# The second MLP in two phases a super, with a seven-product output layer and a one-instruction gate

**Profiler page.** How to read it: one execution, slowest core, us unless ns; L and a number is a source line. 1 busy time by engine, 2 the same in 40 slices (tenths; PEclk the granted TensorE clock), 3 DMA queues, 4 the chain that set the end, 5 groups by cost and what they waited for, 6 DMA issues and landing times.

```text
span 808.2 us, 12677 instructions
## 1 busy us (share of the span) xinstructions
PE 800.6 (99%) x4988; PEld 712.7 (88%) x4988; DVE 498.5 (62%) x721; ACT 385.2 (48%) x603; POOL 148.1 (18%) x211
## 2 busy tenths in 40 slices
PE   7999999999999999999999999999999999999998
PEld 6999999988888888888889989989988998998996
DVE  6866665655445545335646777767666566766664
ACT  4544433433334333433435566565555456556553
POOL 2432244403340431304420101210000000000000
PEclk9999999999999999999999999999999999999999
DMA  7653365434342443327664363478433258424202
GB/s 261 215 166 110 112 207 199 147 107 160 124 166 79 138 136 118 118 91 261 243 222 160 125 251 133 166 269 360 169 136 138 91 216 331 169 97 178 92 0 79
DMA packets 42619, 132.17 MB, mean 164 GB/s; under 512 B 7104, under 2 KB 11968, under 8 KB 42560
## 3 DMA queue, kind: packets, MB, share of 16 engines
q1 hardware_dynamic: 30288, 84.17, 29.3%
q0 software_dynamic: 12128, 46.93, 16.8%
q10 hardware_dynamic: 144, 0.26, 0.1%
HBM read 91.49 MB, written 35.91 MB: 158 GB/s over the span
## 4 chain that ended last, share of the span: by engine, by line
PE 98%; DVE 1%; DMA 0%; ACT 0%; issue 0%; DVEq 0%
PE psum L1158 8%; PE psum L1157 8%; PE psum L1301 8%; PE psum L1302 8%; PE psum L1156 8%; PE psum L1300 8%; PE psum L1143 8%; PE psum L1144 8%; PE psum L1145 8%; PE psum L1280 7%; PE psum L1278 7%; PE psum L1279 7%; PE psum L1100 1%; PE psum L1066 1%; PE psum L1132 1%; PE psum L1133 1%
## 5 line engine op out<-in xcount | busy, mean ns | idle before, releaser
L828 DVE TENSOR_TENSOR pool_words<-psum,pool_words 128x512 f32<-128x512 f32 (+1 forms) x80 | 50.6, 632 | 112.7 <-ACT pool_words L580 112.7
L1158 PE MATMUL psum<-g_hi,w_lo 128*128 128x512 f32 (+1 forms) x320 | 117.5, 367 | 0.0
L1157 PE MATMUL psum<-g_lo,w_hi 128*128 128x512 f32 (+1 forms) x320 | 117.5, 367 | 0.0
L1156 PE MATMUL psum<-g_hi,w_hi 128*128 128x512 f32 (+1 forms) x320 | 117.5, 367 | 0.0
L1143 PE MATMUL psum<-x_hi,w_hi 128*128 128x512 f32 (+1 forms) x300 | 111.9, 373 | 0.0
L1145 PE MATMUL psum<-x_hi,w_lo 128*128 128x512 f32 (+1 forms) x300 | 110.2, 367 | 0.0
L1144 PE MATMUL psum<-x_lo,w_hi 128*128 128x512 f32 (+1 forms) x300 | 110.2, 367 | 0.0
L580 ACT ACTIVATE pool_words<-psum 128x512 f32<-128x512 f32 (+1 forms) x80 | 44.3, 553 | 134.3 <-PE psum L1145 126.4
L1280 PE MATMUL psum<-w_hi,w_lo 128*128 128x384 f32 x288 | 96.5, 335 | 0.0
L1278 PE MATMUL psum<-w_hi 128*128 128x384 f32 x288 | 96.5, 335 | 0.0
L1279 PE MATMUL psum<-w_lo,w_hi 128*128 128x384 f32 x288 | 96.4, 335 | 0.0
(11 more groups left out here) (122 smaller groups left out, 1508.6 us busy)
## 6 DMA issues: line engine op xcount, KB each, us to landing
w_hi<-s_hi SPq DMA_DIRECT2D x24, 896.0 KB, 5.0
w_lo<-s_lo SPq DMA_DIRECT2D x24, 896.0 KB, 7.0
w_hi<-t_hi SPq DMA_DIRECT2D x18, 384.0 KB, 5.5
w_lo<-t_lo SPq DMA_DIRECT2D x18, 384.0 KB, 6.6
pool_words<-w_out POOLq DMA_DIRECT2D x26, 256.0 KB, 4.1
pool_words<-qT SPq DMA_DIRECT2D x18, 256.0 KB, 4.2
pool_words<-v SPq DMA_DIRECT2D x18, 256.0 KB, 4.4
pool_words<-w POOLq DMA_DIRECT2D x18, 256.0 KB, 3.7
```

The source lines that it names most:

```text
L1156: pe.matmul(ps, w_hi[:, 1, cols], g_hi[:, s, here], start=f == 0, stop=False)
L1157: pe.matmul(ps, w_hi[:, 1, cols], g_lo[:, s, here], start=False, stop=False)
L1158: mm = pe.matmul(ps, w_lo[:, 1, cols], g_hi[:, s, here], start=False, stop=f == FT - 1)
```

**Timings so far.**

| | before |
|---|---|
| median of 3 runs | 810.87 us |
| the profiled execution's own time | 810.03 us |
| its span | 808.2 us |
| matmul engine (PE) busy | 800.6 us (99%) |
| weight loads (PEld) busy | 712.7 us (88%) |
| VectorE (DVE) busy | 498.5 us (62%) |
| ScalarE (ACT) busy | 385.2 us (48%) |
| GpSimd (POOL) busy | 148.1 us (18%) |
| share of PE in the chain that ended last | 98% |
| granted clock of the matmul engine | 1.0 |
| moved by DMA | 132.17 MB, mean 164 GB/s |

**Computes.**

```python
# q, k, v: (4, 8, 576, 64); w_in: (512, 2048), w_out: (2048, 512); all float32
attn = softmax(q_c @ k_c.T / 8) @ v_c        # inside chunks of 64 positions
x = attn.transpose(0, 2, 1, 3).reshape(2304, 512)
h = x @ w_in;   g = h - tanh(h);             y = g @ w_out      # first MLP
h = y @ w2_in;  g = h * tanh(log1p(exp(h))); out = g @ w2_out   # second MLP (Mish)
```

**Modification.**

- Each super's second MLP is now two phases: all eight pairs' products, then the whole output layer. The gated blocks of a super stay in SBUF between them.
- The output layer is seven products too (order M1, M5, M2, M7, M3, M6, M4), each in four units (28 units a super). A unit is 12 matmuls of 384 columns. Weights are now the stationary operand and tokens the moving one, so the output comes out transposed and is turned on the host.
- The sums of gated blocks: one on VectorE (t1), three on GpSimd (t2, t3, t4), 768 wide.
- The weight sums that are made in the first MLP and kept in HBM are now those of w_out; they are loaded in 14 halves a super (two transfers of 512 KB each) through a ring of four. Those of w_in are made again in each super: raw blocks are loaded, added by GpSimd, and split by ScalarE and VectorE.
- The gate is one ACT.Mish over 768 columns. C21 is copied by VectorE. The products of consecutive pairs alternate between two pairs of PSUM banks.

```diff
-RUN_TRIPLES = {pair: 11 if pair >= ALL_PAIRS - OUT_TILES else 12 for pair in range(FIRST_RUN, ALL_PAIRS)}
+OUT_ORDER = (M1, M5, M2, M7, M3, M6, M4)
+OUT_BANKS = {M1: 0, M6: 0, M2: 2, M7: 4, M4: 4, M5: 6, M3: 6}
+QUADS = PAIRS // 2
+UNITS = 7 * QUADS
+HALVES = 14
...
             # GpSimd
+            def t2(s, q):
+                pool.wait_ge(unit_lo_done, UNITS * s + QUADS + q + 1)
+                pool.wait_ge(gate_done, 2 * (PAIRS * s + 2 * q + 2))
+                b12, b22 = home(0, q)[:, 1, :], home(1, q)[:, 1, :]
+                pool.tensor_tensor(b12, b22, b12, ALU.subtract).then_inc(t_done, 1)
...
+            for s in range(SUPERS):
+                for j in range(PAIRS):
+                    if s == 0 and j >= 2:
+                        store_step(EARLY_STEPS + j - 2)
+                    if 2 <= j + 1 < PAIRS:
+                        add_in(PAIRS * s + j + 1)
...
+                if s + 1 < SUPERS:
+                    add_in(PAIRS * (s + 1))
+                for q in range(QUADS):
+                    t2(s, q)
+                for q in range(QUADS):
+                    t3(s, q)
+                for q in range(QUADS):
+                    t4(s, q)
...
             # SyncE
+            def load_half(s, h):
+                if h >= 4:
+                    sp.wait_ge(unit_used, 2 * (UNITS * s + 2 * (h - 4) + 2))
...
+                sp.dma_start(w_hi[:, 1, r * words:(r + 1) * words].bitcast(f32), s_hi[b, :, at:at + words]).then_inc(half_loaded[r], 16)
+                sp.dma_start(w_lo[:, 1, r * words:(r + 1) * words].bitcast(f32), s_lo[b, :, at:at + words]).then_inc(half_loaded[r], 16)
...
+                for h in range(4, HALVES):
+                    load_half(s, h)
+                    if more and h - 4 < 7:
+                        sp.wait_ge(product_ready, 7 * (n + PAIRS))
+                        load_tokens(s + 1, RUN_ORDER[h - 4])
...
             # ScalarE
-            def u_exp(u):
...
-            def inverse(u):
...
+            def gate(n, i):
+                act.wait_ge(sums_taken, 4 * n + 3 + i)
+                words = home(i, n % PAIRS // 2)[:, :, n % 2 * HALF_TOKENS:(n % 2 + 1) * HALF_TOKENS]
+                act.activation(words, words, ACT.Mish).then_inc(gate_done, 1)
...
+                for j in range(PAIRS):
+                    n = PAIRS * s + j
+                    keep_part(n, M1)
+                    if j == PAIRS - 1:
+                        unit_hi(UNITS * s)
+                    elif j > 0:
+                        gate(n - 1, 0)
+                    keep_part(n, M6)
+                    keep_part(n, M5)
+                    if s == 0 and j > 0:
+                        step_hi(EARLY_STEPS + j - 1)
+                    if 2 <= j + 1 < PAIRS:
+                        in_hi(n + 1, 1)
+                        in_hi(n + 1, 2)
+                    if j == PAIRS - 1:
+                        gate(n - 1, 0)
+                        unit_hi(UNITS * s + 1)
+                    if j > 0:
+                        gate(n - 1, 1)
+                    if j + 2 < PAIRS:
+                        in_hi(n + 2, 0)
+                more, after = s + 1 < SUPERS, PAIRS * (s + 1)
+                gate(after - 1, 0)
+                gate(after - 1, 1)
+                for at in range(2, UNITS):
+                    unit_hi(UNITS * s + at)
...
             # VectorE
-            def clamp(u):
...
-            def square_term(u):
...
-            def gate_ratio(u):
...
-            def gate_product(u):
...
+                for at in range(2, UNITS):
+                    unit_lo(UNITS * s + at)
...
+                    if at == 25:
...
+                        out_sum(s, M6, third_sum, 4, out_words[0, 1], 1)
+                        out_sum(s, M6, second_sum, 4, out_words[1, 1], 3)
+                last_sum(s, 0)
+                last_sum(s, 1)
...
             # TensorE
-            def y2(u, j):
...
+            def out_unit(u):
+                s, k, q = u // UNITS, u % UNITS // QUADS, u % QUADS
+                i = OUT_ORDER[k]
+                pe.wait_ge(unit_lo_done, u + 1)
+                if q % 2 == 0:
+                    h = 2 * k + q // 2
+                    pe.wait_ge(half_loaded[half_at(h)], half_loads(s, h))
...
+                for d in range(2):
+                    ps = out_ps(i)[:, d, :]
+                    for h in range(2):
...
+                        pe.matmul(ps, a_hi, u_hi[:, cols], start=first, stop=False, skip_group_check=shared)
+                        pe.matmul(ps, a_hi, u_lo[:, cols], start=False, stop=False, skip_group_check=shared)
+                        mm = pe.matmul(ps, a_lo, u_hi[:, cols], start=False, stop=end, skip_group_check=shared)
+                    mm.then_inc(unit_used, 1)
...
+            y1(GROUPS - 1, FT - 3)
             y1(GROUPS - 1, FT - 2)
             y1(GROUPS - 1, FT - 1)
+            for s in range(SUPERS):
+                for j in range(PAIRS):
+                    for i in RUN_ORDER:
+                        product(PAIRS * s + j, i)
+                for at in range(UNITS):
+                    out_unit(UNITS * s + at)
```

More of the change, by code:

```diff
@@ L97, with stored_before @@
 STEP_AT = {at: k for k, at in enumerate(SLOTS)}
-LATE_STEP_AT = {2 + _i: EARLY_STEPS + _i for _i in range(7)}
-LATE_SPLIT_AT = {2 + _i: FT - LAST_LAG - 1 + _i for _i in range(LAST_LAG + 1)}
+STEP_PLACE = [0 if k >= EARLY_STEPS + 4 else k % 2 for k in range(len(STEPS))]
+def stored_before(k, place):
+    return 32 * STEP_PLACE[:k].count(place)
+PREP_AT = {5: (0, 0), 7: (0, 1), 8: (0, 2), 11: (1, 0), 13: (1, 1), 14: (1, 2)}
 LAST_WEIGHT_STEP = {p: STEPS.index(("weights", p, 2)) for p in range(PAIRS)}
@@ L326, in load_raw @@
             def load_raw(p):
[L327 to L344, removed]
+                pool.dma_start(raw[p % 2], w2_out[p]).then_inc(raw_loaded[p % 2], 16)
@@ new lines, in add_blocks @@
+            def add_blocks(at, done, before):
+                a22, a11, a12, a21 = (at[:, i * BLOCK:(i + 1) * BLOCK] for i in range(4))
+                pool.tensor_tensor(a22, a21, a22, ALU.add).then_inc(done, 1)
+                pool.wait_ge(done, before + 1)
+                pool.tensor_tensor(a21, a11, a21, ALU.subtract).then_inc(done, 1)
+                pool.wait_ge(done, before + 2)
+                pool.tensor_tensor(a11, a22, a11, ALU.subtract).then_inc(done, 1)
+                pool.wait_ge(done, before + 3)
+                pool.tensor_tensor(a12, a12, a11, ALU.subtract).then_inc(done, 1)
@@ L410, in _ @@
                 store_step(k)
-            load_w2_out(0)
-            load_w2_out(1)
-            for f in range(LAST_LAG + 1, FT):
+            for f in range(FT):
                 if (GROUPS - 1, f) in STEP_AT:
                     store_step(STEP_AT[GROUPS - 1, f])
-                if f - LAST_LAG + 1 < FT - LAST_LAG - 1:
-                    load_w2_out(f - LAST_LAG + 1)
+                if f in PREP_AT and PREP_AT[f][1] == 0:
+                    add_in(PREP_AT[f][0])
             pool.wait_ge(step_lo_done, EARLY_STEPS)
@@ L479, in _, with store_out @@
+            def store_out(s, block, sums, tiles=slice(0, 2)):
+                sp.wait_ge(out_sums, 6 * s + sums)
+                i, j = block
+                to = out[s, 2 * i + tiles.start:2 * i + tiles.stop, :, j * HALF_TOKENS:(j + 1) * HALF_TOKENS]
+                sp.dma_start(to.rearrange("d p n -> p d n"), out_words[block][:, tiles, :]).then_inc(out_stored[2 * i + j], 16)
             load_qk(0)
@@ L501, in _ @@
             before = FT * (GROUPS - 1)
-            for pair in range(2):
-                sp.wait_ge(h_ready, before - (-(pair + 1) * 7 * BLOCK // D_MODEL))
-                load_slot(pair)
+            load_raw_in(0)
+            load_raw_in(1)
             for i in range(7):
@@ L508, in _ @@
                 load_tokens(0, i)
-            for pair in range(ALL_PAIRS):
-                if 2 <= pair + 1 < ALL_PAIRS:
-                    sp.wait_ge(product_ready, 7 * pair)
-                    load_slot(pair + 1)
-                if pair % PAIRS == PAIRS - 1 and pair + 1 < ALL_PAIRS:
-                    for at, i in enumerate(RUN_ORDER):
-                        sp.wait_ge(product_ready, 7 * pair + at + 1)
-                        load_tokens(pair // PAIRS + 1, i)
-                if pair % PAIRS == 1 and pair > PAIRS:
-                    store_out(pair // PAIRS - 1)
-            store_out(SUPERS - 1)
-            for j in range(OUT_TILES):
-                sp.wait_ge(out_stored[j], 16 * SUPERS)
+            load_raw_in(2)
+            load_raw_in(3)
+            for s in range(SUPERS):
+                n, more = PAIRS * s, s + 1 < SUPERS
+                load_half(s, 0)
+                load_half(s, 1)
+                for j in range(4, PAIRS):
+                    load_raw_in(n + j)
+                if more:
+                    load_raw_in(n + PAIRS)
+                load_half(s, 2)
+                load_half(s, 3)
+                if more:
+                    load_raw_in(n + PAIRS + 1)
```

(227 more changed lines are left out.)

483 lines of the change are left out of this document (180 added, 303 removed).

**After the run.** Change in run time: +1.5%.

The kernel became slower: 822.93 us, the median of 4 runs (822.29 to 823.53), against 811.01 us before, now of 4 runs (810.82 to 811.56). The ratio is 1.0146, with a 95% interval of 1.0128 to 1.0163. The profiled execution took 822.99 us, its span is 821.2 us.

A forecast was written before the change was run, and what follows sets the result against it. The prediction took the matmul engine to set the time: 810.9 us before, less 21.4 us from the output layer's matmuls, plus 4.5 us of stalls, gives 794 us, with a range of 789 to 801 us.

The forecast's parts named there:

- The gain of 21 us: Output layer: 864 matmuls at 228 ns (196.8 us) become 1008 at 174 ns (175.4 us), taking 21.4 us from the path.
- The unit of 2.09 us: Output layer: one output unit of 12 matmuls of 384 columns lasts 2.09 us on the matmul engine.
- the stalls, put at 4.5 us: Matmul engine waiting to be fed, over all three supers: 4.5 us added to the time.
- both keep up on average: Output units: ScalarE's 0.85 us and VectorE's 0.95 us per unit fit within the unit's 2.09 us.
- they start some 20 us ahead, so they fit: GpSimd's queue: eight sums of 2.2 us precede the fourth product's last unit, but start early enough.
- the token steps in super 0's pairs: First super's product pairs: token steps cost 1 to 2 us of stalls in all.
- The term of 0.8 us at each output phase's start: Output phase start: gates, high and low parts after the last pair's sums make the third unit 0.8 us late.
- 0.3 us at its double sum: Near each output phase's end: the double sum costs 0.3 us more.
- The strongest way to slower: Transfers in output phases of supers 0 and 1: at 230 GB/s about 83 us each, kernel 840; slower overall had chance 0.05.

**Why the prediction was wrong.**

The forecast was 794 us, a gain of 17; the kernel took 822.9, a loss of 12.

**The gain of 21 us was there.** The prediction counted 1008 output matmuls of 384 columns at 174 ns in place of 864 of 512 at 228 ns. In the kernel after, the product phases of supers 1 and 2 held 336 matmuls in 58.3 us, 173.5 ns each, and with the sums of gated blocks moved from GpSimd to VectorE the last output phase took 58.2 us. The unit of 2.09 us was right too. With the measured stalls in place of the forecast ones the sum comes out: from the span before, 808.2 - 21.4 + 35.2 = 822.0 us, against a span of 821.2.

**The step that failed: the stalls, put at 4.5 us, were 35.2 us.** Within it, the sentence "both keep up on average", with 0.95 us for a low part, took VectorE's 0.95 us from instructions that met no GpSimd sum. The kernel before held a sign of it, in its timeline at 386 us:

```profile
386.05 2.22 POOL L376 TENSOR_TENSOR pool_words<-pool_words 128x768 f32<-128x768 f32 x1 [5.09 <-DVE o L849]
387.08 1.74 DVE L833 TENSOR_TENSOR g_lo<-pool_words,g_hi 128x512 fp32r<-128x512 f32 x1 [0.52 <-ACT g_hi L587]
```

A low part of 512 columns (L833), 0.68 us elsewhere, took 1.74 us beside a GpSimd sum. The GpSimd sums were costed only as a queue that must be in time ("they start some 20 us ahead, so they fit"). With additions in their place that no unit waited for, the loss stayed the same, so lateness of the sums was not the cause. What they did is hold up VectorE: a subtraction between SBUF tiles of 768 columns took 2.6 us beside them and 0.95 us without, while one with an operand in PSUM stayed at 0.94 us. Twelve sums of about 2.5 us (2.2 in the forecast) fill some 30 us of each output phase, and in that time VectorE starts one low part every 2.5 us where the matmul engine wants a unit every 2.09. In supers 0 and 1 two low parts of weights stand among them and wait for a sum each, 4.56 us for the two; the matmul engine then waits 4.2 and 4.1 us and runs on at the lower clock level, 320 ns from start to start in place of 173.5. So these phases lost 8.2 and 7.8 us, and super 2's, without such parts, 2.5. This is the main cause of the measured outcome: the three output phases lost 18.5 us. With the sums left out they lost 1.8. With additions that read a gated block but write a scratch tile, for which no unit waits, the kernel took 823.6 us, as slow as the changed one. With the sums done by VectorE itself it took 808.4 us, 0.36% faster than before the change.

The Trainium skill, SBUF — State Buffer, in "SBUF: two separate sides", says that the port pair which VectorE and GpSimd share is an exclusive lock and no split of bandwidth: of an operation of VectorE with two SBUF inputs and one of GpSimd that reads SBUF, the one that starts first has it for the whole instruction and the other waits. The trace agrees in the main: 2.6 us is the 0.95 us of the low part and most of a GpSimd sum (1.84 us where such a sum ran beside a VectorE subtraction that had to wait for it), and the operation with a PSUM input is untouched at 0.94 us. One case at the end of this text goes further than one instruction.

**The second cause, and the term most underrated: the token steps in super 0's pairs, 1 to 2 us in the prediction, 16.7 us in the run.** A token step splits one operand of the last super into its high and low part and stores both to HBM; the prediction gave no working for its price. ScalarE refills a single buffer for the last token steps and must wait until its content has landed in HBM. One such store was issued among 2 MB of weight loads, and ScalarE could go on 9.9 us after; the matmul engine idled 5.9 us and then ran at a granted clock of 0.50, with 16 matmuls in 5 us. With those loads held back until that store had landed, the wait after its issue was 3.6 us and the phase 7.6 us shorter, but the next store met the loads instead and the kernel still took 821.9 us (one run). With the loads behind both stores, the token sums moved to VectorE and the block sums too, the kernel took 797.8 us, 1.6% faster than before. Super 0's product phase was then 64.9 us: between 67.4 us with the loads behind one store and 64.9 lie the token sums and the later loads together, which no run parts. 6.6 us stay, in six waits at which VectorE's addition to a product's result comes late behind the token work in its queue; that is read from the trace and not tested by a run.

The Trainium skill, DMA: Bandwidth & Descriptors, in "Issuing engines are not separate DMA queues", says that transfers of all issuing engines run on the same 16 DMA engines and interleave. The trace agrees in that GpSimd's store was not apart from SyncE's loads: 9.9 us beside them, 3.6 without.

**The term of 0.8 us at each output phase's start and 0.3 us at its double sum** was too high, and right in one place alone: with the block sums left out, all three phases lost 1.8 us together, where 3.3 were forecast. The late third unit cost 0.7 us in super 0 and nothing in the other two, no double sum cost anything, and the other 1.1 us came in super 1 at units that the prediction had not named.

**The strongest way to slower** was put at the transfers, as 230 GB/s in the output phases. In the kernel after they ran at 286 and 277 GB/s there, and at 312 GB/s with the sums on VectorE, in a phase 5.5 us shorter. So the rate of the loads was no limit; the transfers did cost time, but through the late landing of a store of 768 KB.

**What to carry to other kernels.**

Before work is given to GpSimd because it is idle, look at what VectorE does in the same stretch: if that reads two SBUF tiles, add the two durations (here 0.95 + 1.84 = 2.8 us, against 2.5 measured), and compare the sum with what the matmul engine consumes in that time (here 2.09 us). In this kernel VectorE did a moved sum and a low part in 1.8 us together, less than the low part alone took beside GpSimd. Count everything in VectorE's queue, not the unit's own part alone. And a buffer that waits for its own store is as late as the transfers issued around the store: put large loads that are needed later behind it, behind all such stores and not just the one that was seen to wait.

**What the runs showed of the hardware.**

- The hold-up depends on GpSimd's operands. With both operands and the result in one place an addition of 768 columns took 2.1 us and VectorE's low parts 2.2 us; with operands in two places most low parts took 2.5 to 2.6 us. Over twelve additions that is most of the difference between phases of 62 and 67 us, since the matmul engine wants a unit every 2.09 us.
- A single VectorE instruction can be held for more than one GpSimd instruction: in super 0's products a subtraction of 384 columns, 0.55 us when alone, took 3.1 us beside one GpSimd addition of 768 columns (1.84 us) and the next of 256 (0.74 us). It is recorded as starting 0.16 us before the first and ended 0.42 us after the second:

```profile
450.62 3.11 DVE L1049 TENSOR_TENSOR w_hi_words<-w_hi_words 128x384 f32<-128x384 f32 x1
450.78 1.84 POOL L412 TENSOR_TENSOR pool_words<-pool_words 128x768 f32<-128x768 f32 x1
452.57 0.74 POOL L370 TENSOR_TENSOR w_lo_words<-w_lo_words 128x256 f32<-128x256 f32 x1
```

- A store of GpSimd (two transfers of 384 KB) with a single load of 512 KB issued 1.6 us before it let ScalarE go on after 3.6 us; issued among 2 MB of further loads, after 9.9 us.
